# The product with v over all 576 queries of a head in one accumulator, read out once per engine

### Which function is being tuned?

```python
scores = q @ k.T / sqrt(64) + (cum[:, None] - cum[None, :])   # cum = cumsum(log(clip(f)))
scores = where(causal, -1e9, scores)
attn = exp(scores - max(scores)); attn = attn / (sum(attn) + 1e-9)
x = (attn @ v)                                   # per head 576 x 64, all in float32
x = x.reshape(2304, 512)
h = x @ w_in; x = maximum(0.01 * h, h) @ w_out   # 512 -> 2048 -> 512
h = x @ w2_in; s = h * softmax(h)                # 512 -> 1024
y = layernorm(s) * g; out = y @ w2_out           # 1024 -> 512
```

### What was edited?

The accumulator of a head becomes one stretch of 576 columns at the end of banks 6 and 7: 64 columns in bank 6 and all 512 of bank 7. The first key block is multiplied in two pieces (queries 0 to 63 and 64 to 575), and each other block in one piece up to the last query. These products are issued in steps 1, 2 and 3 of the five, where all five steps had some. The copy of the lower rows and the add are each one operation of 576 columns per head. They stand in steps 4 and 9 of a pair, the add behind `lower` of its step. A product waits for the add of the head before it.

```diff
+        pv_flat = bank[:, 6:8, :].rearrange("p a b -> p (a b)")
+
+        def pv_rows(r0, r1):
+
+            return pv_flat[r0:r1, 2 * 512 - S:2 * 512]
...
                 g, s = 2 * hp + hh, STEPS * hp + k
                 act.wait_ge(turned, s + 1)
                 if i == 0 and not first:
-                    act.wait_ge(pv_done, 2 * g - 2)
+                    act.wait_ge(pv_done, g - 1)
                 nc.scalar.activation(pt_view(pth[hh], i), turned_view(k, i), ACT.Copy).then_inc(pt_hi, 1)
 
-            def copy_low(hp, hh, half):
+            def copy_low(hp, hh):
 
                 g = 2 * hp + hh
-                act.wait_ge(pv_done, 2 * g + half + 1)
+                act.wait_ge(pv_done, g + 1)
                 if not (isinstance(g, int) and g == 0):
-                    act.wait_ge(o_done, 2 * g + half - 1)
-                nc.scalar.activation(o_low[:, HALF * half:HALF * half + HALF], bank[D:P, 6 + half, 0:HALF],
-                                     ACT.Copy).then_inc(o_low_done, 1)
+                    act.wait_ge(o_done, g)
+                nc.scalar.activation(o_low[:], pv_rows(D, P), ACT.Copy).then_inc(o_low_done, 1)
 
             def chunk_hi(cn, p, k):
 
...
                     if k == 4 and not first:
                         spread_rinv(hp - 1)
 
-                    if k == 0 and not first:
-                        copy_low(hp - 1, 0, 1)
-                    if k == 2 and not first:
-                        copy_low(hp - 1, 1, 0)
-                    if k == 5 and not first:
-                        copy_low(hp - 1, 1, 1)
-                    if k == 7:
-                        copy_low(hp, 0, 0)
+                    if k == 4 and not first:
+                        copy_low(hp - 1, 1)
+                    if k == 9:
+                        copy_low(hp, 0)
                     if k < STEPS - AHEAD:
                         exp(hp, k + AHEAD)
                     elif not last:
...
             act.wait_ge(x_done, PPB)
             pair(PAIRS - 1, False, True)
             spread_rinv(PAIRS - 1)
-            copy_low(PAIRS - 1, 0, 1)
-            copy_low(PAIRS - 1, 1, 0)
-            copy_low(PAIRS - 1, 1, 1)
+            copy_low(PAIRS - 1, 1)
 
             act.wait_ge(x_done, PAIRS)
 
...
                 nc.vector.tensor_tensor(pt_view(ptl[hh], i), turned_view(k, i), f32(pt_view(pth[hh], i)), ALU.subtract
                                         ).then_inc(pt_lo, 1)
 
-            def combine(hp, hh, half):
+            def combine(hp, hh):
 
                 g = 2 * hp + hh
-                dve.wait_ge(o_low_done, 2 * g + half + 1)
+                dve.wait_ge(o_low_done, g + 1)
                 if hh == 0 and not (isinstance(hp, int) and hp == 0):
                     dve.wait_ge(x_done, hp)
-                cols = slice(HALF * half, HALF * half + HALF)
-                nc.vector.tensor_tensor(o_pair[D * hh:D * hh + D, cols], bank[0:D, 6 + half, 0:HALF], o_low[:, cols],
-                                        ALU.add).then_inc(o_done, 1)
+                nc.vector.tensor_tensor(o_pair[D * hh:D * hh + D, :], pv_rows(0, D), o_low[:], ALU.add).then_inc(o_done, 1)
 
             def chunk_lo(cn, p, k):
                 dve.wait_ge(xs_hi, KD * cn + k + 1)
...
                     if k == STEPS - 1:
                         reciprocal(hp)
 
-                    if k == 1 and not first:
-                        combine(hp - 1, 0, 1)
-                    if k == 3 and not first:
-                        combine(hp - 1, 1, 0)
-                    if k == 6 and not first:
-                        combine(hp - 1, 1, 1)
                     if k == 7 and not first:
                         if not last:
                             dve.wait_ge(sc_ready, STEPS * hp + STEPS + 2)
                         normalise(hp - 1, offset(hp - 1))
-                    if k == 8:
-                        combine(hp, 0, 0)
                     lower(hp, k)
+                    if k == 4 and not first:
+                        combine(hp - 1, 1)
+                    if k == 9:
+                        combine(hp, 0)
                     if last and k >= STEPS - KD:
                         chunk_lo(0, 0, k - STEPS + KD)
 
...
             with dve.Fori(1, PAIRS - 1) as hp:
                 pair(hp, False, False)
             pair(PAIRS - 1, False, True)
-            combine(PAIRS - 1, 0, 1)
-            combine(PAIRS - 1, 1, 0)
-            combine(PAIRS - 1, 1, 1)
+            combine(PAIRS - 1, 1)
             normalise(PAIRS - 1, offset(PAIRS - 1))
 
 
...
                 turned_rinv.then_inc(rinv_row, 1)
 
 
-            WEIGHED = (((0, 0), (0, 1)), ((0, 2),), ((1, 0), (1, 1)), ((1, 2),), ((1, 3), (1, 4)))
-            assert QB == 5 and 2 * P < HALF <= 3 * P
-
-            def weigh(hp, hh, half, j):
+            WEIGHED = ((), (0,), (1, 2), (3, 4), ())
+
+            def weigh(hp, hh, j):
 
                 g = 2 * hp + hh
-                q0, q1 = HALF * half, HALF * half + HALF
                 if j == 0:
-                    pe.wait_ge(pt_lo, QB * g + (3 if half == 0 else QB))
-                    if half == 0:
-                        pe.wait_ge(v_lo, g + 1)
+                    pe.wait_ge(pt_lo, QB * g + QB)
+                    pe.wait_ge(v_lo, g + 1)
                     if not (isinstance(g, int) and g == 0):
-                        pe.wait_ge(o_done, 2 * g + half - 1)
-                last_key = (q1 - 1) // P
-                a0 = max(q0, P * j)
+                        pe.wait_ge(o_done, g)
+                pieces = [(0, D), (D, S)] if j == 0 else [(P * j, S)]
                 for t in (pth, ptl):
-                    last = mm(bank[:, 6 + half, a0 - q0:HALF], v_hl[hh][:, j, :], t[hh][:, j, a0:q1],
-                              start=(j == 0 and t is pth), stop=(j == last_key and t is ptl))
-                if j == last_key:
+                    for q0, q1 in pieces:
+                        last = mm(pv_flat[:, 2 * 512 - S + q0:2 * 512 - S + q1], v_hl[hh][:, j, :], t[hh][:, j, q0:q1],
+                                  start=(j == 0 and t is pth), stop=(t is ptl and (q1 == D or j == QB - 1)))
+                if j == QB - 1:
                     last.then_inc(pv_done, 1)
 
             def pair(hp, first, last):
...
                     elif not last:
                         scores(hp + 1, k + AHEAD - STEPS)
                     turn(hp, k, first)
-                    for half, j in WEIGHED[k % QB]:
+                    for j in WEIGHED[k % QB]:
                         if k >= QB:
-                            weigh(hp, 0, half, j)
+                            weigh(hp, 0, j)
                         elif not first:
-                            weigh(hp - 1, 1, half, j)
+                            weigh(hp - 1, 1, j)
 
             pe.wait_ge(consts, 5)
             pe.wait_ge(dve_consts, 6)
...
                 pair(hp, False, False)
             pair(PAIRS - 1, False, True)
             pe.wait_ge(x_done, PAIRS - 1)
-            for parts in WEIGHED[:2]:
-                for half, j in parts:
-                    weigh(PAIRS - 1, 1, half, j)
             turn_rinv(PAIRS - 1)
-            for parts in WEIGHED[2:]:
-                for half, j in parts:
-                    weigh(PAIRS - 1, 1, half, j)
+            for j in range(QB):
+                weigh(PAIRS - 1, 1, j)
 
 
             def hidden(cn, p, n, first):
```

More of the change, by code:

```diff
@@ L492, in split_v @@
                 if not first:
-                    pool.wait_ge(pv_done, 2 * g - 2)
+                    pool.wait_ge(pv_done, g - 1)
                 pool.sem_inc(waited)
@@ L522, in _ @@
                 if n == pt_late:
-                    pool.wait_ge(pv_done, 2 * HEADS)
+                    pool.wait_ge(pv_done, HEADS)
                 pool.wait_ge(win_dma[n % 2], 16 * (n // 2) + 16)
@@ L823, in normalise @@
                 dve.wait_ge(rinv_row, hp + 1)
-                dve.wait_ge(o_done, 4 * hp + 4)
+                dve.wait_ge(o_done, 2 * hp + 2)
                 nc.vector.tensor_tensor(xflat[:, bass.ds(pair_offset, S)], rinv_rows, o_pair[:], ALU.mult
@@ L1125, in project @@
                     if n == 0:
-                        pe.wait_ge(o_done, 2 * HEADS)
+                        pe.wait_ge(o_done, HEADS)
                 elif n == 0:
```

### Where does the old version spend its time?

One profiled execution on the slowest core, in us unless ns is written; L12 is line 12 of the kernel. 1 busy time (PEld: TensorE's weight loads), 2 busy tenths in 40 slices (PEclk: granted clock), 3 DMA queues, 4 the chain that ended last, 5 costly groups with the idle time before them and its releaser, 6 DMA issues.

```text
span 860.9 us, 15586 instructions
## 1 busy us (share of the span) xinstructions
PE 828.5 (96%) x4800; PEld 753.2 (87%) x4800; DVE 554.1 (64%) x1226; ACT 385.4 (45%) x870; POOL 265.5 (31%) x272
## 2 busy tenths in 40 slices
PE   3999999999999999999999999999999999999986
PEld 2788888888799999999989999999997888777765
DVE  5788888889888644334334344433457888888882
ACT  3899999999911111111111111111125655555552
POOL 5678778788665100000000000000644111111100
PEclk9899999999989999999999999999999999999998
DMA  6566566655344200000000000000230333333331
GB/s 148 151 158 155 148 148 156 157 154 153 89 123 128 74 26 1 1 1 1 1 3 1 1 1 1 1 1 1 88 99 35 110 121 99 122 122 122 120 107 54
DMA packets 56776, 68.41 MB, mean 79 GB/s; under 512 B 23392, under 2 KB 39904, under 8 KB 56736
## 3 DMA queue, kind: packets, MB, share of 16 engines
q1 hardware_dynamic: 56736, 67.87, 28.4%
HBM read 54.67 MB, written 13.18 MB: 79 GB/s over the span
## 4 chain that ended last, share of the span: by engine, by line
PE 78%; DVE 12%; issue 4%; ACT 2%; DMA 1%; POOL 0%; SPq 0%; DVEq 0%; ACTq 0%; POOLq 0%
PE bank L1116 23%; PE bank L1132 15%; PE bank L1062 8%; PE bank L1136 8%; PE bank L1029 6%; PE bank L1016 4%; PE bank L1012 4%; PE bank L1168 4%; PE bank L1190 3%; DVE solu L935 2%; DVE st L929 2%; DVE y_t L947 2%; PE bank L1193 1%; DVE st L968 1%; DVE ytl L961 1%
## 5 line engine op out<-in xcount | busy, mean ns | idle before, releaser
L649 ACT ACTIVATE slope_h<-bank 128x384 f32<-128x384 f32 x96 | 47.3, 493 | 329.3 <-PE bank L1116 329.3
L892 DVE TENSOR_TENSOR g<-bank,slope_h 128x384 f32<-128x384 f32 x96 | 53.5, 557 | 205.8 <-ACT slope_h L649 205.8
L1116 PE MATMUL bank<-xl,winh 128*128 128x384 f32 x384 | 128.5, 335 | 1.1 <-issue 1.1
L1116 PE MATMUL bank<-xh,winh 128*128 128x384 f32 x384 | 128.7, 335 | 0.6 <-issue 0.6
L1132 PE MATMUL bank<-gh,wouth 128*128 128x384 f32 x384 | 128.4, 334 | 0.2 <-DVE gh L896 0.2
L1116 PE MATMUL bank<-xh,winl 128*128 128x384 f32 x384 | 128.5, 335 | 0.0
L1132 PE MATMUL bank<-gh,woutl 128*128 128x384 f32 x384 | 128.3, 334 | 0.0
L517 POOL TENSOR_SCALAR w2inh<-win_raw 128x512 fp32r<-128x512 f32 x8 | 5.3, 665 | 323.6 <-PE bank L1116 321.4
L575 ACT ACTIVATE sc<-sc,negmax 128x128 f32<-128x128 f32 (+4 forms) x160 | 96.2, 601 | 16.9 <-DVE negmax L784 15.6
L784 DVE CUSTOM_DVE_ANT_0 sc<-bank,dec 128x128 f32<-128x128 f32 (+4 forms) x160 | 86.0, 538 | 21.3 <-PE bank L1029 11.5
L790 DVE TENSOR_TENSOR ptl<-bank,pth 128x128 fp32r<-128x128 f32 (+4 forms) x160 | 76.9, 480 | 9.5 <-ACT pth L584 8.5
(11 more groups left out here) (108 smaller groups left out, 1827.7 us busy)
## 6 DMA issues: line engine op xcount, KB each, us to landing
qk_raw<-in_qkT SPq DMA_DIRECT2D x64, 288.0 KB, 4.3
dec<-cum_scratch SPq DMA_DIRECT2D x31, 288.0 KB, 3.3
y_scratch<-yq SPq DMA_DIRECT2D x16, 512.0 KB, 2.7
yT<-y_scratch SPq DMA_DIRECT2D x64, 128.0 KB, 2.8
win_raw<-in_w_in SPq DMA_DIRECT2D x24, 256.0 KB, 3.0
wout_raw<-in_w_out SPq DMA_DIRECT2D x18, 256.0 KB, 2.8
out_x<-o_t SPq DMA_DIRECT2D x18, 256.0 KB, 2.9
v_raw<-in_v SPq DMA_DIRECT2D x32, 128.0 KB, 3.0
```

The lines of the kernel that those rows point to most:

```text
L892: nc.vector.tensor_tensor(g32[:], bank[:, hidden_bank(n), 0:CH], slope_h[:], ALU.max).then_inc(h_act, 1)
L1116: last = mm(o, w[:, n, k, :], x[:, k, :], start=(m == 0), stop=(m == len(passes) - 1))
```

### What were the times without the change?

| | before |
|---|---|
| time, median of 3 (lowest to highest) | 862.05 us (861.39 to 862.88) |
| the profiled execution: time, span | 862.73 us, 860.9 us |
| TensorE matmul / weight load busy | 828.5 us (96%) / 753.2 us (87%) |
| VectorE busy | 554.1 us (64%) |
| ScalarE busy | 385.4 us (45%) |
| GpSimd busy | 265.5 us (31%) |
| product of v with `pth` (L1062), all five forms | 256 matmuls, 78.1 us busy |

### Did it help?

Run time went up by 2.1%.

| | before | after |
|---|---|---|
| time, median of 4 | 862.46 us | 879.37 us (877.93 to 880.93) |
| ratio to before (95% interval) | | 1.0209 (1.0165 to 1.0253) |
| the profiled execution: time, span | 862.73 us, 860.9 us | 880.93 us, 879.1 us |
| matmuls | 4800, 828.5 us busy | 4672, 833.0 us busy |
| VectorE / ScalarE busy | 554.1 / 385.4 us | 551.5 / 380.9 us |

The account below looks back on a forecast made before the run. No engine was clearly the limit; the ring of hand-offs in attention was. A 0.8 us delay, given back, left each pair 0.1 us ahead, about 1 us over 16 pairs: 861.0 us predicted, range 856.5 to 866.0.

Parts of the forecast that it names:

- The merged operations: Per head, one ScalarE copy and one VectorE add of 576 columns replace two each; forecast from 0.77 and 0.76 us.
- VectorE's and ScalarE's hand-offs: Attention stage: score tiles pass between engines in fixed order, so each link's time counts, not one engine's busy sum.
- The delay of the exponential behind the spreading, the copy and the add: Step 4: VectorE's add waits for ScalarE's spreading and copy, so the exponential of step 9's tile begins about 0.8 us later.
- the strongest way to the other side: Step 4's waits are not absorbed, 0.3 us per pair stay, time 867 us; slower by over 0.2% had chance 0.30.
- the steps behind it give this back: Between steps 5 and 3, four half-wide copies and adds are gone, leaving a pair ahead by 0.1 us or so.
- TensorE's saving: Products with v, 12 per head for 16: 0.2 us per head, 6 us over 32 heads if all counted; it doesn't.

### Why was the prediction wrong?

**The main cause.** The change made the kernel slower, 879.4 against 862.5 us, or 1.13 us for each pair of heads. Each head's product is now read out by one copy and one add, and the add stands ahead of a 576-column decay on VectorE. There the reciprocals' spreading (0.73 us), the copy (0.65 us), the add (0.75 us), the decay (0.76 us) and the exponential wait for each other across two engines. Before the change VectorE and ScalarE had time to spare there, and TensorE set the pace: the chain that ended last was TensorE's work for 99 per cent of the stretch from 50 to 220 us, and TensorE waited for no other engine in it. The merged operations did not fit into the spare time of their new place. From the start of the spreading to the start of the exponential it went from 1.93 us to 3.02 us once per pair of heads. The experiment that isolates it: in kernels that leave out queries 0 to 63 and give the heads two accumulators, the add ahead of the decay took 865.6 us and 14.16 us per pair, the add behind it 850.1 us and 13.48 us per pair. Only the add's place differs between these two, with one wait for the transposed output that moved along with it.

**Why there was no better place.** With one accumulator, the add can't simply be put later. Behind the decay, in the full computation, the kernel took 883.4 us, and with the whole read-out one step later 878.3 us, against 879.4 us as changed: TensorE then waited for the add, up to 1.1 us per pair, before the next head's first product. With queries 0 to 63 left out and the late add, a second accumulator took a pair from 14.53 to 13.48 us. So, in the kernels that leave those queries out, the one accumulator costs nothing by itself where the add was put (14.17 against 14.16 us per pair with one or two), but it closes the places where the add would be cheap. The two half-wide accumulators of the kernel before kept those open, as their order has it: one half could be read while the other was multiplied.

**What was right.** That VectorE's and ScalarE's hand-offs count, and not their busy time, held for the kernel after the change. The merged operations were forecast at no more than 0.77 us (copy) and 0.76 us (add) and measured 0.65 and 0.75 us. The delay of the exponential behind the spreading, the copy and the add was foreseen and placed on the right chain, and its failure to be absorbed was named as the strongest way to the other side.

**The step that failed.** The prediction said that the delay in step 4, of the exponential of step 9's tile, is 0.8 us and that the steps behind it give this back, because four half-wide copies and adds are gone there; a pair of heads came out 0.1 us ahead. Measured from the start of the spreading to the start of that exponential, the delay was 3.02 - 1.93 = 1.09 us. A second one was not named: at step 9 the time from the rounding copy to the 576-column exponential went from 130.38 - 128.08 = 2.30 us to 125.29 - 122.71 = 2.58 us, 0.28 us more. Of these 1.37 us only 0.24 came back, since a pair lost 1.13 us. Cut at the 576-column exponentials, the half of a pair that ends with step 4's went from 123.20 - 116.86 = 6.34 us to 132.84 - 125.29 = 7.55 us, and the other half from 130.38 - 123.20 = 7.18 us to 125.29 - 118.21 = 7.08 us. So the delay of step 9 was made good, and that of step 4 was not.

Little came back because what was removed had not been on the path. TensorE set the pace before, and much of the removed work stood in time in which VectorE waited anyway. The prediction needed 0.9 us back per pair (0.8 lost, 0.1 ahead), which is two half-wide adds at their full 0.45 us. In the kernel before, two of the four adds of a pair stood in steps 1 and 6, between the decay of 128 columns and the remainder of the next tile. VectorE's timeline of the kernel before, step 1:

```profile
130.53 0.29 DVE L784 CUSTOM_DVE_ANT_0 sc<-bank,dec 128x128 f32<-128x128 f32 x1
130.75 0.09 DVE L784 DVE_READ_ACCUMULATOR2_ANT negmax<- 128x1 f32 x1
130.80 0.45 DVE L800 TENSOR_TENSOR o_pair<-bank,o_low 64x288 f32<-64x288 f32 x1
131.69 0.42 DVE L790 TENSOR_TENSOR ptl<-bank,pth 128x256 fp32r<-128x256 f32 x1 [0.44 <-ACT pth L584]
```

and the same place after the change:

```profile
125.38 0.27 DVE L783 CUSTOM_DVE_ANT_0 sc<-bank,dec 128x128 f32<-128x128 f32 x1
125.59 0.08 DVE L783 DVE_READ_ACCUMULATOR2_ANT negmax<- 128x1 f32 x1
126.46 0.42 DVE L789 TENSOR_TENSOR ptl<-bank,pth 128x256 fp32r<-128x256 f32 x1 [0.80 <-ACT pth L590]
```

Even with the 0.45 us add in the gap VectorE idled 0.44 us. Taking the add out left a gap of 0.80 us. From the start of the short decay to the start of the remainder it is 131.69 - 130.53 = 1.16 us with the add and 126.46 - 125.38 = 1.08 us without it: 0.08 us came back for an operation of 0.45. In step 6 nothing did: there VectorE had idled 0.76 us for TensorE just ahead of the decay, the same stretch took 124.93 - 124.12 = 0.81 us with the add, and it takes about 1.08 us in every step 1 and 6 after the change.

**The alternative's size.** The strongest way to the other side was put at 0.3 us left per pair and 867 us. It was the right mechanism at a quarter of its size: 1.13 us per pair, 879.4 us.

**TensorE's saving.** The prediction took no engine for the limit, said that TensorE waits for the other two between its steps, and so counted next to nothing of the up to 6 us that it estimated for 12 products in place of 16. This step failed too, as the trace of the kernel before shows no wait of TensorE for the others from 50 to 220 us. No run shows the saving in the time, since after the change TensorE was held up: its weight loads took 73.7 us in 100. Before, matmuls showed 99.4 us busy in 100 and weight loads 83.7, and only the waits told that TensorE set the pace. The Trainium skill, in "Perfetto Trace Analysis", section "Identifying the Most-Contended Engine", says that matmul busy time is a poor measure of how close TensorE is to its roofline, and names weight-load time as a better one. This trace has the two 16 us in 100 apart, and neither share says who waits for whom.

**How much is shown.** The add's place is worth 0.68 us per pair (14.16 - 13.48) in the kernels that leave out 64 queries. The changed kernel takes 0.46 us per pair more than the same kernel with those queries left out (14.63 - 14.17); that is the price of these 64 queries in this order, of which the longer add and copy are (0.750 - 0.683) + (0.647 - 0.595) = 0.12 us per head, 0.24 per pair. How much the kernel before would gain from leaving them out wasn't tried, so the sum of the two, 1.14 us, being close to the 1.13 measured is no proof. A full computation with two accumulators wasn't tried either: 1,152 columns are more than two banks. That TensorE set the pace before is read from the trace, and no run took work from TensorE alone. The run in which two half-wide adds were moved, with nothing merged, agrees with it: TensorE waited 0.97 us per pair for them, and a pair took 0.85 us more.

### What carries over to other kernels?

When several engines pass tiles around in program order, look first for an engine that waits for none of the others: here it set the pace, though the busy shares lay close together. Then price an edit by where each operation stands in the chain and not by its busy time. An operation in a gap is nearly free (0.08 us came back for one of 0.45 us here), and merging it with another into a place where the slack is short can cost more than was saved. Before two read-outs are merged into one, look at what the split gave: here it let one accumulator half be read while the other was filled, and with the whole accumulator read at once every place that was tried for the add held up one engine or another. Where a loss moves to another engine when an operation is moved, try the move together with a second buffer; neither edit alone showed the gain here, and both together did.

### What did the runs show of the hardware that was not expected?

In the last stage, an operation of one element per partition on VectorE took on average four times as long in one kernel as in another, and the difference goes with when GpSimd worked. In the kernel before, one `newton` operation that began at 766.64 us took 1.24 us beside a GpSimd operation for `x2l` (765.73 to 767.87 us). In the late-add kernel with two accumulators the one at 768.48 us took 0.22 us and ended before GpSimd began at 769.24. The group rows, first of before (from 642 to 861 us), then of the late add with two accumulators (from 639 to 848 us):

```profile
L538 POOL TENSOR_TENSOR x2l<-xT,x2h 128x512 fp32r<-128x512 f32 x16 | 28.2, 1765 | 141.4 <-ACT x2h L654 141.4
...
L968 DVE SCALAR_TENSOR_TENSOR st<-st 128x1 f32<-128x1 f32 x18 | 16.2, 902 | 1.7 <-ACT st L691 1.7
```

```profile
L542 POOL TENSOR_TENSOR x2l<-xT,x2h 128x512 fp32r<-128x512 f32 x16 | 20.6, 1288 | 142.2 <-PE bank L1155 95.3 <-ACT x2h L651 46.9
...
L961 DVE SCALAR_TENSOR_TENSOR st<-st 128x1 f32<-128x1 f32 x18 | 3.9, 216 | 6.5 <-ACT st L688 6.5
```

902 against 216 ns, 18 times, is 12.3 us of VectorE's time, and the stage was 10 us shorter; that the one accounts for the other is not shown. The Trainium skill, in "SBUF — State Buffer", section "Who interferes with whom", says that a VectorE instruction with two SBUF inputs contends with a GpSimd instruction that reads SBUF. The rows agree with it: the VectorE operation and the GpSimd one (1765 against 1288 ns) are both longer in the kernel where they overlap. Why the stage settled into the better rhythm in the four kernels with left-out queries is open; the code of the stage is the same in all of them. Single executions of the kernel before reached from 852.9 to 863.9 us in those rounds, so its time is not fixed either; none of these executions was traced.

Also in the last stage of the kernel before, TensorE stood idle for 5.09 us (until 842.04). The products behind it were 0.43 us apart (842.63, 843.06) at first and 0.23 us apart from 847.12 on (847.35, 847.58). The granted clock was 0.50 from 842.04 to 846.40 us, which is the level of 1.2 GHz, and 1.00 from 847.12 to 855 us, which is 2.4 GHz; from 830 to 861 us it was 0.88 on average.
